# Attention, feed-forward and expert routing on one core: router in four column groups, first keys on a second queue, identity products ahead of two stages, a later wait for constants

**Profiler page.** How to read it: one execution, slowest core, us unless ns; L and a number is a source line. 1 busy time by engine, 2 the same in 40 slices (tenths; PEclk the granted TensorE clock), 3 DMA queues, 4 the chain that set the end, 5 groups by cost and what they waited for, 6 DMA issues and landing times.

```text
span 751.8 us, 12875 instructions
## 1 busy us (share of the span) xinstructions
PE 683.6 (91%) x4032; PEld 540.7 (72%) x4032; DVE 433.7 (58%) x1027; ACT 397.1 (53%) x969; POOL 159.0 (21%) x217
## 2 busy tenths in 40 slices
PE   5999999999979999999999999999999999507895
PEld 3555656555568999998998999899989998404452
DVE  4676766666446676567656756665576567401222
ACT  2566676666645566555746565666556555201110
POOL 1767676676600000001000000100010001100000
PEclk9899999999989999999999999999999999758998
DMA  7355755553110002000200020002000000157831
GB/s 182 96 159 130 187 157 140 151 130 113 48 59 1 1 1 85 1 1 9 84 0 0 8 84 0 0 0 84 0 12 11 31 0 3 46 176 248 261 122 64
DMA packets 79851, 54.20 MB, mean 72 GB/s; under 512 B 61256, under 2 KB 64328, under 8 KB 79808
## 3 DMA queue, kind: packets, MB, share of 16 engines
q1 hardware_dynamic: 76192, 49.31, 22.4%
q10 hardware_dynamic: 1840, 3.02, 1.4%
q0 software_dynamic: 1776, 1.33, 0.6%
HBM read 41.83 MB, written 16.14 MB: 77 GB/s over the span
## 4 chain that ended last, share of the span: by engine, by line
PE 56%; DVE 6%; issue 3%; DMA 3%; ACT 2%; ACTq 2%; POOL 0%; DVEq 0%; POOLq 0%
PE hidden L805 9%; PE hidden L806 8%; PE hidden L807 8%; PE rows_out L819 8%; PE rows_out L820 8%; PE rows_out L818 8%; PE expert_out L915 3%; DMA tile_x<-x_sorted 2%; PE tile_hidden L897 2%; PE misc L839 2%; PE turned_y L829 1%; DVE log L1064 1%; DVE g L1065 1%; DVE series L1061 1%; ACTq L688 1%
## 5 line engine op out<-in xcount | busy, mean ns | idle before, releaser
L805 PE MATMUL hidden<-x_high,w_in_high 128*128 (+1 forms) x384 | 133.2, 347 | 10.0 <-DVEq L1067 5.9
L939 ACT ACTIVATE mag<-hidden 128x384 f32<-128x384 f32 x96 | 47.2, 492 | 162.6 <-PE hidden L807 159.8
L806 PE MATMUL hidden<-x_low,w_in_high 128*128 (+1 forms) x384 | 130.2, 339 | 0.0
L807 PE MATMUL hidden<-x_high,w_in_low 128*128 (+1 forms) x384 | 130.0, 338 | 0.0
L820 PE MATMUL rows_out<-w_out_high,g_low 128*128 128x512 f32 x288 | 113.2, 393 | 0.0
L819 PE MATMUL rows_out<-w_out_low,g_high 128*128 128x512 f32 x288 | 113.2, 393 | 0.0
L818 PE MATMUL rows_out<-w_out_high,g_high 128*128 128x512 f32 x288 | 112.8, 392 | 0.4 <-DVE g_low L1074 0.4
L764 POOL DMA_INDIRECT x_sorted<-y,slot x18 | 19.1, 1061 | 426.9 <-DVE slot L1115 423.2
L805 PEld LDWEIGHTS hidden<-x_high,w_in_high 128*128 128x128 f32 x384 | 72.9, 190 | 15.3 <-DVEq L1067 8.2
L431 ACT ACTIVATE probs<-scores,neg_max 128x128 f32<-128x128 f32 (+3 forms) x128 | 67.1, 530 | 23.6 <-DVE neg_max L506 19.5
L261 POOL TENSOR_SCALAR probs<-probs,inverse 128x128 f32<-128x128 f32 (+3 forms) x128 | 66.0, 535 | 53.5 <-DVE inverse L527 53.5
(11 more groups left out here) (141 smaller groups left out, 1065.6 us busy)
## 6 DMA issues: line engine op xcount, KB each, us to landing
w<-in_moe_w_dram SPq DMA_DIRECT2D x12, 1024.0 KB, 8.2
x_heads<-x_pair SPq DMA_DIRECT2D x16, 288.0 KB, 2.1
x_raw<-x_heads SPq DMA_DIRECT2D x6, 768.0 KB, 5.6
out_dram<-y SPq DMA_DIRECT2D x6, 768.0 KB, 4.1
q_nat<-in_q_dram SPq DMA_DIRECT2D x32, 128.0 KB, 2.5
k_nat<-in_k_dram SPq DMA_DIRECT2D x32, 128.0 KB, 2.5
v_nat<-in_v_dram SPq DMA_DIRECT2D x32, 128.0 KB, 2.4
stage<-in_moe_w_in_dram SPq DMA_DIRECT2D x8, 512.0 KB, 4.5
```

Source lines behind the costliest of these rows:

```text
L805: nc.tensor.matmul(o, win["high"][:, k, cols], high, start=(k == 0), stop=False)
L806: nc.tensor.matmul(o, win["high"][:, k, cols], low, start=False, stop=False)
L807: last = nc.tensor.matmul(o, win["low"][:, k, cols], high, start=False, stop=(k == K - 1))
```

**Old kernel.**

| | us |
|---|---|
| median of three executions | 752.98 (750.88 to 753.20) |
| profiled execution, its own time | 753.57 |
| its span in the trace | 751.8 |
| TensorE products busy | 683.6 (91% of the span) |
| VectorE busy | 433.7 (58%) |
| ScalarE busy | 397.1 (53%) |
| GpSimd busy | 159.0 (21%) |
| mean granted TensorE clock, as a share of full speed | 0.965 |

**Reference program.**

```python
# attention, 4 batches x 8 heads, 576 tokens, 64 wide, block-causal by 64
scores = np.where(mask, scale * np.matmul(q, k.transpose(0, 1, 3, 2)), -1000000000.0)
attn = np.exp(scores - np.max(scores, axis=-1, keepdims=True))
attn = attn / (np.sum(attn, axis=-1, keepdims=True) + 1e-09)
x = np.matmul(attn, v)                       # laid out as 2304 tokens x 512
# feed-forward, 512 -> 2048 -> 512
h = x @ w_in
g = np.maximum(h, 0.0) + np.log1p(np.exp(-np.abs(h)))
x = g @ w_out
# mixture of 8 experts, top one, 512 -> 1024 -> 512; tokens may skip it
do_compute = x @ w_skip > 0
logits = x[do_compute] @ w_gate              # 512 x 8
e_idx = np.argmax(logits, axis=1)
# gate_w: the softmax probability of the chosen expert
out = x.copy()
out[mask] += gate_w[mask, None] * (np.maximum(x[mask] @ w1[e], 0.0) @ w2[e])   # for each expert e
```

**Patch.** The keys of the first pair are issued by ScalarE's queue while SyncE's queue issues the queries. TensorE multiplies the identity by itself 5 times ahead of attention and 6 times ahead of the feed-forward. The weights of the router, 9 columns, are padded with zeros to 32; each of the four 128-row parts of the router then writes its own group of 32 rows of one PSUM tile for all 384 tokens, ScalarE copies the tile, and three products with a 0/1 matrix (`quarters`) add the four groups and turn the result. These come at chunk 7 and chunk 8; the steps of the router behind them come one chunk later than before. VectorE builds `quarters` at the head of the feed-forward, and the wait for GpSimd's constants moves from there to the first `choose`. `ended` now shares the memory of `parts`.

```diff
@@ -28,6 +28,8 @@
 TILES = 3
 SLOTS = 4
 NOWHERE = 1 << 20
+WARM_FIRST, WARM_FEED = 5, 6
+GROUP = 32
 ROUND = 64
 
 
@@ -101,7 +103,7 @@
             win = {p: sb(feed, f"w_in_{p}", [P, DM // P, FF], F32R) for p in ("high", "low")}
             wout = {p: sb(feed, f"w_out_{p}", [P, FF // P, DM], F32R) for p in ("high", "low")}
             x_raw = sb(feed, "x_raw", [P, DM // P, TILES * P])
-            router = sb(feed, "router", [P, DM // P, E + 1])
+            router = sb(feed, "router", [P, DM // P, GROUP])
             x_stored = sem("x_stored")
             attention(nc, qf, kf, vf, w_in, w_out, w_gate, w_skip, x_heads, ident, win, wout, x_raw, router,
                       x_stored, sem, sb, ps, (B, H, S, D, PAIRS, JP, CH, FULL, TAIL, SCALE, DM, FF, E))
@@ -185,7 +187,8 @@
             def load_qk(p):
                 if p > 1:
                     sp.wait_ge(s["turned_ready"], turned_count(p - 3, "ends"))
-                for nat, src in ((q_nat, qf), (k_nat, kf)):
+
+                for nat, src in ((q_nat, qf), (k_nat, kf)) if p > 0 else ((q_nat, qf),):
                     for two in range(2):
                         sp.dma_start(nat[:, p % 2, 0:FULL, two, :],
                                      src[2 * p + two, 0:FULL * P, :].rearrange("(c p) d -> p c d", p=P))\
@@ -373,6 +376,9 @@
                 last.then_inc(s["mixed_right_ready"], 1)
 
             pe.wait_ge(s["ident_ready"], 1)
+
+            for _ in range(WARM_FIRST):
+                nc.tensor.matmul(scores[:, 0, 0:P], ident[:], ident[:], start=True, stop=True)
             for name in ("q", "k", "ends"):
                 turn_qk(0, name)
             for p in range(PAIRS + 2):
@@ -412,6 +418,11 @@
 
         @block.scalar
         def _(act):
+            for two in range(2):
+                nc.scalar.dma_start(k_nat[:, 0, 0:FULL, two, :], kf[two, 0:FULL * P, :].rearrange("(c p) d -> p c d", p=P))\
+                    .then_inc(qk_loaded[0], 16)
+            nc.scalar.dma_start(k_nat[0:TAIL, 0, FULL, :, :], kf[0:2, FULL * P:S, :].rearrange("a p d -> p a d"))\
+                .then_inc(qk_loaded[0], 16)
             nc.scalar.preload_act_table_set("natural_log_exp_and_others")
 
             def exponent(p, i, two):
@@ -494,6 +505,7 @@
             step = Chain(dve, s["sums_step"])
             nc.vector.memset(v_nat[TAIL:P, :, :, FULL, :], 0.0)
             nc.vector.memset(sums[:], 1.0)
+            nc.vector.memset(router[:], 0.0)
             nc.vector.memset(probsT[TAIL:P, :, FULL, FULL * P:S], 0.0).then_inc(s["zeros_ready"], 1)
 
             def two_maxima(p):
@@ -610,6 +622,8 @@
         g_high = sb(own, "g_high", [P, RING, T], F32R)
         g_low = sb(own, "g_low", [P, RING, T], F32R)
         yT = sb(own, "yT", [P, K, T])
+        parts = sb(own, "parts", [P, T])
+        quarters = sb(own, "quarters", [P, E + 1])
         before = sb(own, "before", [P, P], BF16)
         ones = sb(own, "ones", [P, P], BF16)
         expert_id = sb(own, "expert_id", [P, TILES, E])
...
...
@@ -829,17 +844,23 @@
                     last = nc.tensor.transpose(turned_y[:, t % 2, k * P:k * P + P], y[:, t, k * P:k * P + P], ident[:])
                 last.then_inc(s["y_turned"], 1)
 
-            def router_logits(n, t):
-                pe.wait_ge(s["yT_copied"], TILES * n + t + 1)
-                if t == 0:
-                    need(pe, s["slots_ready"], n)
-
-                tok = slice(t * P, t * P + P)
+            def router_parts(n):
+
+                pe.wait_ge(s["yT_copied"], TILES * (n + 1))
+                need(pe, s["slots_ready"], n)
+                pe.sem_inc(s["waited"], 1)
                 for k in range(K):
-                    last = nc.tensor.matmul(logits_ps[:, t, :], yT[:, k, tok], router[:, k, :],
-                                            start=(k == 0), stop=(k == K - 1))
-                if t == TILES - 1:
-                    last.then_inc(s["logits_ready"], 1)
+                    last = nc.tensor.matmul(misc[k * GROUP:(k + 1) * GROUP, 0:T], router[:, k, :], yT[:, k, :],
+                                            start=True, stop=True)
+                last.then_inc(s["parts_ready"], 1)
+
+            def router_logits(n):
+
+                pe.wait_ge(s["parts_copied"], n + 1)
+                pe.sem_inc(s["waited"], 1)
+                for t in range(TILES):
+                    last = nc.tensor.matmul(logits_ps[:, t, :], parts[:, t * P:t * P + P], quarters[:], start=True, stop=True)
+                last.then_inc(s["logits_ready"], 1)
 
             def ranks(n):
 
@@ -853,12 +874,16 @@
 
                 if f in (4, 5, 6):
                     turn_rows(n, f - 4)
-                if f in (5, 6, 7):
-                    router_logits(n, f - 5)
-                if f == 11:
+                if f == 7:
+                    router_parts(n)
+                if f == 8:
+                    router_logits(n)
+                if f == 12:
                     ranks(n)
 
-            pe.wait_ge(s["constants_ready"], 1)
+
+            for _ in range(WARM_FEED):
+                nc.tensor.matmul(hidden[:, 0, 0:P], ident[:], ident[:], start=True, stop=True)
             for f in range(F):
                 hidden_chunk(0, f)
                 if f >= LAG:
@@ -978,7 +1003,10 @@
                     copy_rows(n)
                 if f in (4, 5, 6):
                     copy_turned(n, f - 4)
-                if f == 9:
+                if f == 7:
+                    act.wait_ge(s["parts_ready"], n + 1)
+                    nc.scalar.copy(parts[:], misc[:, 0:T]).then_inc(s["parts_copied"], 1)
+                if f == 10:
                     act.wait_ge(s["shifted_ready"], n + 1)
                     nc.scalar.activation(exps[:], shifted[:], ACT.Exp).then_inc(s["exps_ready"], 1)
 
@@ -1043,7 +1071,10 @@
         @block.vector
         def _(dve):
             step = Chain(dve, s["vector_steps"])
-            dve.wait_ge(s["constants_ready"], 1)
+
+            step.then(nc.vector.tensor_copy(quarters[:], ident[:, 0:E + 1]))
+            for k in range(1, K):
+                step.then(nc.vector.tensor_tensor(quarters[:], quarters[:], ident[:, k * GROUP:k * GROUP + E + 1], ALU.add))
 
             def split_x(n, k):
                 dve.wait_ge(s["x_high_ready"], K * n + k + 1)
@@ -1075,6 +1106,7 @@
                     .then_inc(s["g_ready"], 1)
 
             def choose(n):
+                dve.wait_ge(s["constants_ready"], 1)
                 dve.wait_ge(s["logits_ready"], n + 1)
                 step.then(nc.vector.tensor_copy(logits[:], logits_ps[:, :, 0:E + 1]))
                 l8 = logits[:, :, 0:E]
@@ -1116,9 +1148,9 @@
                                         ALU.add).then_inc(s["slots_ready"], 1)
 
             def tail(n, f):
-                if f == 8:
+                if f == 9:
                     choose(n)
-                if f == 12:
+                if f == 13:
                     place(n)
 
             for k in range(K):
...
```

More of the change, by code:

```diff
@@ L636, in rest @@
         tile_number = sb(own, "tile_number", [1, MOST + 1, 1])
-        ended = sb(own, "ended", [1, MOST + 1, E])
+        ended = parts[0:1, 0:(MOST + 1) * E].rearrange("p (g e) -> p g e", e=E)
         of_expert = sb(own, "of_expert", [1, MOST + 1, 1])
@@ L653, in rest @@
                  "exps_ready", "chosen_ready", "ranks_ready", "slots_ready", "sorted",
-                 "tally_ready", "closed", "constants_ready", "vector_steps", "constant_steps", "waited")
+                 "tally_ready", "closed", "parts_ready", "parts_copied", "constants_ready", "vector_steps", "constant_steps", "waited")
         s = {n: sem("b_" + n) for n in names}
@@ L1180, in _ @@
             ends = tally[:, 2:3, :].to_broadcast([1, MOST + 1, E])
[L1181 to L1184, removed]
+            step.then(nc.vector.tensor_tensor(ended, tile_number[:].to_broadcast([1, MOST + 1, E]), ends, ALU.is_ge))
+            step.then(nc.vector.tensor_reduce(of_expert[:], ended, X, ALU.add))
+            step.then(nc.vector.tensor_tensor(ended, ended, ends, ALU.mult))
+            step.then(nc.vector.tensor_reduce(since[:], ended, X, ALU.max))
             step.then(nc.vector.tensor_tensor(since[:], tile_number[:], since[:], ALU.subtract))
```

**Effect.** Faster: a run takes 0.67% less time than it did.

| | before | after |
|---|---|---|
| median of 8 executions each, us | 753.25 (750.88 to 755.1) | 747.5 (745.55 to 748.9) |
| ratio of after to before | | 0.9933, 95% interval 0.9914 to 0.9952 |
| span of the profiled execution, us | 751.8 | 745.0 |
| mean granted TensorE clock | 0.965 | 0.973 |

A forecast was written before the change was run, and what follows sets the result against it. The prediction took TensorE to bound the stages touched, through its own time and two late starts. Gains of 1.7 + 0.8 + 3.4 + 1.0 - 0.3 = 6.6 us, less 0.3, gave 746.7 us, likely between 743.5 and 750.3.

The forecast's parts named there:

- First keys sooner: Start of attention: with two queues issuing, keys and first transposition, which waits until 6.25 us, come about 1.7 us sooner.
- Identity products ahead of attention: Start of attention: products run while the first keys load may bring TensorE's full clock earlier, put at 0.8 us.
- Hand-over: Start of feed-forward: 1.3 us earlier without the constants' wait, first chunk 2.1 instead of 4.2 us at full clock; sum 3.4 us.
- Router: Router between chunks: four groups overlap in part like score products, 2.2 us instead of 2.4 in five blocks; gain 1 us.
- Last block: Router's last block: nothing hides the copy of about 0.5 us, so it loses 0.3 us.
- Later `choose` and `place`: VectorE in the feed-forward: these later steps stand closer to the splits of x; 0.3 us taken off the gain.

**Why the total was close and most of its terms were not.**

The kernel became 5.75 us faster (753.25 to 747.5 us, ratio 0.9933 with 0.9914 to 0.9952), where 6.3 us had been forecast (746.7 from 752.98). The main cause is the router in four column groups: with it alone the five blocks in which it stands between chunks took 3.65 us less, and the kernel 750.19 us instead of 752.17. The second is the order of the first loads, which let GpSimd finish its first split of the weights sooner and kept TensorE's clock up at 20 us (2.25 us in the trace, 1.7 us when timed alone). The third is the hand-over to the feed-forward (2.5 us in the trace; not timed alone). The total came out near the forecast because misses in opposite directions made up for each other, which is luck.

- **First keys sooner, 1.7 us: wrong mechanism.** The forecast took the time of the issue for the time of the arrival. With the keys' queue alone the first transposition started at 6.22 us, against 6.25 before. The 0.28 us that the changed kernel shows (5.97) are not the queue's either: with the keys put back on SyncE's queue it started at 5.99. The keys were issued 1.86 us sooner, but landed 3.5 to 4.0 us after their issue instead of 2.4, beside the queries of two pairs. The Trainium skill says the same in "DMA: Bandwidth & Descriptors", section "Issuing engines are not separate DMA queues": DMAs of different engines run on the same 16 DMA engines, and a second issuing engine saves only the time of issuing. This trace agrees, and shows where the saved issue time went: everything behind the first pair on SyncE's queue moved up by 1.8 us. The first block of weights was the one that mattered. GpSimd's 3.5 us split of it stood ahead of its scaling of the first probabilities, and TensorE waited for those. With the keys back on their queue attention ended 2.24 us later; with only the weights' load moved ahead in the kernel before, it ended 1.78 us sooner, though its first probabilities were turned only 0.36 us sooner (20.18 against 20.54 us). There most of the gain is the clock that did not fall. So this gain had no term in the forecast, and stood by luck where the 1.7 us for the keys had been.
- **Identity products ahead of attention, 0.8 us: nothing.** They were to bring the full clock earlier. The first four transpositions took 1.11 us with them and 1.08 without, as long as four at half clock near 25 us in the kernel before (1.06), though 1.00 is recorded as granted at 6 us. Without them attention ended at 205.38 us, with them at 206.10, and the clock did not fall at 20 us in either. It fell in the three kernels in which TensorE had waited about 1 us or more for GpSimd's scaled probabilities, one of them with the identity products, and in no other.
- **Hand-over, 3.4 us: right mechanism, too large.** It gave 2.5 us. The start came 0.72 us sooner instead of 1.3: the four operations for the 0/1 matrix took 1.5 us, against 0.8 in the kernel with the new router alone. The first of them, a copy, made the difference: 0.86 us beside GpSimd's memsets, 0.17 us where GpSimd was at rest. From the first product to chunk 2 another 1.8 us came from the full clock, where 2.1 had been forecast. Without the identity products the clock fell to half in the window from 210 us (0.62 granted, 1.00 with them), and 0.7 us was lost. The other 1.1 us are not split further: the fall can be shorter without them too. With the keys' queue alone, which kept the wait for the constants, this stretch took 9.83 us, against 10.28 before.
- **Router, 1.0 us: the largest miss.** It gave 3.6 us. The forecast read from the score products in quadrants that eight instructions overlap into about three times the length of one (1.19 against 0.415 us), and took the same for the router. The starts of the score products show what that was: in the one group read they come in pairs, at 30.3, 30.6, 30.9 and 31.1 us, four waves of two. The router's eight start in two waves of four, the second 0.3 to 0.4 us behind the first, and take 0.78 us where 1.6 us was forecast. "TensorEngine Tiling (Array Packing)" of the Trainium skill, section "Key Properties", says that tiles work independently and can run loads and products in parallel; the trace agrees for four groups of columns. Counted from `mag` of chunk 5 to `mag` of chunk 9, the chunks between which the router stands, a block took 20.16 us before and 19.25 (once 19.31) after: 0.9 us less in each of five blocks where 0.2 had been forecast. The rest of these blocks took 1.0 us more in all.
- **Last block, a loss of 0.3 us: right.** From `mag` of the last chunk to the first scatter, the changed kernel took 0.34 us more.
- **Later `choose` and `place`, a loss of 0.3 us: not seen as a wait.** TensorE's idle time ahead of a chunk on VectorE was 6.0 us in all against 5.9 before. But of the 1.0 us just named, 0.6 lie behind chunk 9, where these steps now stand. Every kernel with the new router shows it; that it is the later steps is not shown.
- **The end was not in the forecast.** At its last `result` the changed kernel is 8.3 us ahead, at the end of the profiled span 6.8, by the medians 5.75. 1.5 us of it lies behind the last `result`, in the last store and the end of the program; the store's landing took 3.6 us against 2.1. More varies in the expert stage, which the change does not touch. It took 91.0 to 91.9 us in four of the eight profiled kernels, the kernel before and the changed one among them, and 93.2 to 93.9 in the other four; in those the granted clock fell a second time within the stage. Whether the change makes such a fall more frequent stays open; one profile per kernel cannot say. So the differences of about 2 us in a trace, sound for the stretch in which they arise, show only in part in the medians.

**What to carry to other kernels.**

A load issued sooner on a second queue may help not by what it loads but by what it lets the first queue reach. Follow the first large transfer behind it, and the engine that must work on it before it serves the bottleneck. Before scaling an overlap from one form of product to another, look at the single starts: waves tell how many groups run together, which a mean times a count does not tell. Where misses cancel, the total confirms nothing; compare the two traces stretch by stretch.

**What the runs showed of the hardware.**

- Four products of 128 x 32 weights on different groups of columns started together and ran about 0.5 us each for 384 float32 columns; eight instructions, in two such waves, were through in 0.78 us. In one group of score products, on 64 x 64 quadrants, two started at a time.
- A 9-column VectorE copy took 0.86 us while GpSimd filled memory beside it and 0.17 us with GpSimd at rest. A 6-column VectorE operation took 1.65 to 2.24 us beside GpSimd's split of the weights (three kernels) and 0.16 us without it (five). "SBUF — State Buffer" of the Trainium skill, section "SBUF: two separate sides", describes a port pair that VectorE and GpSimd take in turn, the loser being blocked; the durations fit that, but no run here separates it from other causes.
- TensorE's granted clock fell to half near 20 us in the three kernels in which it had waited 0.97 to 1.56 us for GpSimd's scaled probabilities and had been busy 1.84 to 2.05 of the 4 us from 16 us. It stayed full in the other five, in which it was busy 2.79 to 3.86 us of them. A single wait does not decide it: one of 1.12 us for ScalarE at 22 us in the changed kernel had no fall behind it. The wait and the fall together cost 1.7 to 2.2 us by the end of attention.
